# A capacity search on one core: the first search's comparisons and counts in two parts, and full-width weights for the counts of 63 candidates

### What is the reference?

```
logits = x @ w_gate
order = np.argsort(-logits.flatten())
for idx in order:
    tok, e = idx // E, idx % E
    if assigned[tok] >= 0 or counts[e] >= cap: continue
    assigned[tok] = e; counts[e] += 1
for e in range(E):
    h = np.maximum(x[assigned == e] @ w1[e], 0.0)
    out[assigned == e] = h @ w2[e]
```

### What was edited?

Three things. In phase 0 the comparison is issued as two instructions, slots 0 to 15 and slots 16 to 30, each with its own signal, and the count waits for the first before its first matmul and for the second before its seventeenth. In the other phases the comparison stays in one piece (ALL). The count's weights are, in phases 2 to 6, always 128 columns wide (LOADED): with 63 candidates each weight load takes its slot's 63 columns and the 65 that lie behind them, and the sums of those extra columns land in rows of p_search that nothing reads. Since the last slots then read up to 65 elements beyond what a comparison of 63 candidates writes, one memset in phase 1 fills 128 elements there. The 128-candidate rounds had 128 columns before, and the 31-candidate rounds keep 31.

```diff
+ALL = range(0, SLOTS),
+LOADED = 2 ** 7
...
             def offer(p, k):
...
-                dve.tensor_tensor(reach(n), wide(free(p)[:, :], n),
-                                  cand[:, 0:n].unsqueeze(1).broadcast_to([P, SLOTS, n]), ALU.is_ge).then_inc(s_reach, 1)
+                for part in (HALVES if p == 0 else ALL):
+                    at = slice(part[0], part[-1] + 1)
+                    dve.tensor_tensor(reach(n)[:, at, :], free(p)[:, at].unsqueeze(2).broadcast_to([P, len(part), n]),
+                                      cand[:, 0:n].unsqueeze(1).broadcast_to([P, len(part), n]), ALU.is_ge
+                                      ).then_inc(s_reach, 1)
...
                 if p == 1:
+                    step(dve.memset(reach_all[:, SLOTS * cands(CLOSE, 0):SLOTS * cands(CLOSE, 0) + LOADED], 0.0))
...
             def count(p, k):
                 n = cands(p, k)
-                pe.wait_ge(s_reach, ASKED[p] + k + 1)
+                width = n if p < CLOSE else LOADED
                 for i in range(SLOTS):
-                    ins = pe.matmul(p_c[0:n, :], reach(n)[:, i, :], takers[:, i, :], start=(i == 0),
-                                    stop=(i == SLOTS - 1))
+                    if p == 0 and i in (HALVES[0][0], HALVES[1][0]):
+                        pe.wait_ge(s_reach, 2 * k + (1 if i == 0 else 2))
+                    if p > 0 and i == 0:
+                        pe.wait_ge(s_reach, len(FAR) + ASKED[p] + k + 1)
+                    ins = pe.matmul(p_c[0:width, :], reach_all[:, i * n:i * n + width], takers[:, i, :],
+                                    start=(i == 0), stop=(i == SLOTS - 1))
                 ins.then_inc(s_count, 1)
```

### What does the profiler show before the change?

The page is one execution under the profiler, slowest core; times in us unless marked ns, Lnnn a source line. Parts: engine busy times, 40 slices in busy tenths (PEclk is TensorE's granted clock), DMA queues, the critical chain, the costliest instruction groups (busy, mean ns, idle before and its releaser), DMA issues. The chain is left out here.

```text
span 845.3 us, 17721 instructions
## 1 busy us (share of the span) xinstructions
PE 806.9 (95%) x6188; PEld 594.5 (70%) x6189; DVE 459.2 (54%) x1243; ACT 319.8 (38%) x810; POOL 149.9 (18%) x147
## 2 busy tenths in 40 slices
PE   8999999979999999999999992799999999999996
PEld 7888888867788777877788772756565665656653
DVE  7899999935333333333333336747768576764000
ACT  3787877744443444334433440011121212112120
POOL 5124333420000000000000000104251322402201
PEclk9999999999999999999999995799999999999999
DMA  8478885227656565567564530325334150527100
GB/s 274 139 241 318 280 266 194 76 80 256 218 170 238 177 234 170 184 223 242 171 209 179 177 103 10 103 76 187 106 120 158 48 187 19 187 96 278 48 10 30
DMA packets 62448, 137.02 MB, mean 162 GB/s; under 512 B 4712, under 2 KB 36848, under 8 KB 62384
## 3 DMA queue, kind: packets, MB, share of 16 engines
q1 hardware_dynamic: 47552, 101.45, 34.7%
q0 software_dynamic: 6912, 23.75, 8.1%
q10 hardware_dynamic: 7920, 10.99, 4.1%
HBM read 117.48 MB, written 18.69 MB: 161 GB/s over the span
## 5 line engine op out<-in xcount | busy, mean ns | idle before, releaser
L1476 PE MATMUL p_o<-w2s,hid_t 128*128 (+1 forms) x432 | 158.3, 502 | 0.0
L1461 PEld LDWEIGHTS p_h<-x_t,w1s 128*128 128x128 f32 x1248 | 145.5, 192 | 6.9
L1461 PE MATMUL p_h<-x_t,w1s 128*128 128x128 f32 x1248 | 147.8, 275 | 0.0
L1941 PE MATMUL p_gh<-g_t,w1s 128*128 128x384 f32 x384 | 132.8, 494 | 0.0
L1957 PE MATMUL p_go<-w2s,g_hid 128*128 128x384 f32 x384 | 131.6, 489 | 0.0
L1476 PEld LDWEIGHTS p_o<-w2s,hid_t 128*128 128x128 f32 x432 | 76.6, 192 | 42.4 <-issue 6.8
L1941 PEld LDWEIGHTS p_gh<-g_t,w1s 128*128 128x128 f32 x384 | 70.0, 190 | 45.7 <-issue 6.1
L1957 PEld LDWEIGHTS p_go<-w2s,g_hid 128*128 128x128 f32 x384 | 70.3, 190 | 42.2
L1308 ACT ACTIVATE hid_t<-p_h 128x512 f32<-128x512 f32 x52 | 31.0, 597 | 179.6 <-PE p_h L1461 179.6
L1651 POOL DMA_INDIRECT g_in<-y_rows,table x24 | 29.6, 1232 | 254.3 <-DVE table L1807 249.4
L1690 ACT ACTIVATE g_hid<-p_gh 128x384 f32<-128x384 f32 x64 | 31.4, 490 | 112.8 <-PE p_gh L1941 112.8
(11 more groups left out here) (269 smaller groups left out, 1139.8 us busy)
## 6 DMA issues: line engine op xcount, KB each, us to landing
w1s<-in_w SPq DMA_DIRECT2D x28, 1536.0 KB, 6.5
kr_t<-in_kr_t SPq DMA_DIRECT2D x24, 512.0 KB, 4.4
w1s<-in_w1b SPq DMA_DIRECT2D x8, 1536.0 KB, 7.3
w2s<-in_w2b SPq DMA_DIRECT2D x8, 1536.0 KB, 10.3
w2s<-in_w POOLq DMA_DIRECT2D x12, 768.0 KB, 6.6
w_pad<-in_w_t SPq DMA_DIRECT2D x24, 256.0 KB, 3.8
v_pad<-in_v_pad SPq DMA_DIRECT2D x24, 256.0 KB, 5.6
y_rows<-y_row ACTq DMA_DIRECT2D x27, 192.0 KB, 1.9
```

The source lines that it names most:

```text
L1461: ins = pe.matmul(p_h[g][:, m, :], w1s[:, q, a, f:f + P], x_t[:, q, a, :], start=(a == 0), stop=(a == KD - 1))
L1476: ins = pe.matmul(p_o[:, :], hid_t[:, m, :], w2s[:, bass.ds(half, 1), m, :].rearrange("p o n -> p (o n)"), start=(m == 0), stop=(m == KF - 1))
L1941: ins = pe.matmul(p_h[n % 3][:, :], w1s[:, p % 2, a, m * P:(m + 1) * P], x_t[:, a, :], start=(a == 0), stop=(a == KD - 1))
```

### What were the times without the change?

| What | Value |
|---|---|
| median of three runs | 847.75 us (847.07 to 849.08) |
| the profiled execution, its own time | 847.66 us |
| span of its trace | 845.3 us |
| PE (TensorE matmul) busy | 806.9 us, 95% |
| PEld (weight load) busy | 594.5 us, 70% |
| DVE (VectorE) busy | 459.2 us, 54% |
| ACT (ScalarE) busy | 319.8 us, 38% |
| POOL (GpSimd) busy | 149.9 us, 18% |
| mean granted TensorE clock | 0.978 of full speed |

### What happened to the run time?

New time over old: 0.9962, so close to no change.

The changed kernel took 844.46 us, the median of six runs (843.67 to 845.09), against 847.67 for six runs of the kernel before on the same chip (846.59 to 849.08). The ratio is 0.9962, with a 95% interval of 0.9949 to 0.9974: faster by 0.26 to 0.51%. The forecast of 844.8 us, in a range of 843.5 to 847.5, held; its terms did so less well than their sum, as the stages show.

The account below looks back on a forecast made before the run. Phase 0 was bound by TensorE and VectorE taking turns, everything from the first product by TensorE; -1.33 - 1.60 = -2.93 us gave 844.8 us from the median of 847.75, range 843.5 to 847.5.

Parts of the forecast that it names:

- Part A: Phase 0, four rounds: two comparisons and two waits hide the first 16 matmuls; gain 0.25 + 3 x 0.36 = 1.33 us.
- the rival by which the split gives nothing: Phase 0: second wait or comparison eats the gain, or it is lost before the first product; 846.1 us, chance 0.08.
- What carries it on: Phase 0 to first product: weights, gathers and dummy matmuls move with VectorE's chain; 0.56 us of cover remains before count(1, 0).
- The clock: Dummy matmuls before count(1, 0): a relatively later clock rise could slow some; put at 0, up to 0.5 us in range.
- Part B: Five counts of 63 candidates, phases 2 to 6: 128-column weights save 0.32 us each, 1.60 us in all.
- The unknown start: 128-column loads starting 126 bytes apart, odd element every other slot: 25 ns pace assumed; column by column would cost +5.2 us.
- The rivals by which odd starts cost something: Five counts: new loads lose the fast pace, 851.6 us, or are no faster than 63 columns, 846.4; chance 0.12 each.
- The first rival: Five counts: odd starts make 128-column loads lose the fast pace, +5.2 us; 851.6 us in total, chance 0.12.
- No new wait: Phase 2, count(2, 0): VectorE's comparison ends 1.2 us before the count, so the shorter count adds no wait.
- 0.32 of its 1.3 us margin goes: Third gather for expert 1, behind count(2, 0): landing at 586.3, needed at 587.61; the shorter count takes 0.32 us of that.

Follow-up runs that it names:

- The kernel with one wait: The kernel with only phase 0's split, changed so TensorE waits for both comparisons before its first matmul; 846.48 us against 847.75, ratio 0.9989.
- the second trace: The changed kernel profiled once more without any edit; 844.22 us against 848.45 for the kernel before, ratio 0.9951.

### Why was the prediction right, point by point?

**Part A.** Forecast 1.33 us, measured 1.34 (17.86 to 16.52), and 1.35 alone. The price of two parts was 0.08 us a round, measured 0.07. A full round gained 0.36 in the forecast and 0.37 in the trace, round 0 0.25 and 0.26, for the reason given: own is late next. Round 1 came close to the same limit, its filled 0.08 us behind VectorE's memset of the tile named before (L1840). The kernel with one wait shows that the hidden matmuls are all of the gain, and the kernel with the split alone that the gain stands by itself; the rival by which the split gives nothing falls.

**What carries it on.** The forecast said nothing takes it back before the first product: 19.38 and 19.37 us. The clock, at zero with up to 0.5 us in the range, cost nothing in the two traces of the changed kernel and 0.60 us in one run of another. That it cost nothing is the luck of these executions, and the reserve was about the right size.

**Part B.** The mechanism was right and the size too small: forecast 5 x 0.32 = 1.60 us, measured 5 x 0.42 = 2.12. The step at fault is the price read as the difference of two pieces of the chain of waits, 1.09 less 0.77. Such a piece begins at the modelled end of the product's matmul before and ends at the modelled end of the count's last matmul. So it has the late entry and the slower pace in it (0.09 and 0.22 us, which is the 0.32 but for 0.01), and it lacks the exit: the product's matmul behind the count starts beneath that modelled end, and is 0.10 us later behind 63 columns. The distance between the product loads on both sides of a count has all three, and the trace of the kernel before showed it. Its loads around count(3, 1), a count of 128 candidates that waits for nothing:

```profile
628.02 0.51 PEld L1941 LDWEIGHTS p_gh<-g_t,w1s 128*128 128x128 f32 x2
628.66 0.10 PEld L1895 LDWEIGHTS p_search<-takers,reach 128*128 128x128 bf16 x1
628.99 0.83 PEld L1895 LDWEIGHTS p_search<-takers,reach 128*128 128x128 bf16 x30 [0.23 <-issue]
629.74 0.30 PEld L1941 LDWEIGHTS p_gh<-g_t,w1s 128*128 128x128 f32 x2
```

Product loads follow each other every 0.32 us. From the last one before the count to the first behind it, that is 629.74 - (628.02 + 0.32) = 1.40 us here, and 620.32 - (617.85 + 0.64) = 1.83 around the count of 63 candidates shown above: 0.43 us, the measured gain but for rounding.

**The unknown start.** The forecast took the 25 ns pace for 128 columns 126 bytes apart, and that is what 30 loads in 0.83 us are. The rivals by which odd starts cost something fall. The first rival's price, column by column, is real all the same: 127 columns at 59 ns make the kernel slower than the one before, by 2.96 us in the products (5 x 0.59), where that rival had 5.2 from its 66 ns.

**No new wait.** "0.32 of its 1.3 us margin goes" was wrong in its margin, twice. It took 587.61, where the chain's piece begins, for the moment of need, and the loads that need the gather start earlier (timeline of PEld in the kernel before):

```profile
587.30 0.40 PEld L1928 LDWEIGHTS p_gx<-ident,g_in 128*128 128x128 f32 x3 [0.31 <-issue]
```

That is 4.20 us after the issue at 583.10, and 3.78 with the shorter count, so 0.6 us beyond the median landing of 3.2 are left. And the median is no bound: this gather landed after 4.2 us in one trace and 4.7 in another. TensorE then stands some 0.36 us, of which 0.20 comes back at the next count. It cost 0.14 us in the changed kernel's first trace. Whether the shorter count makes it more frequent stays open; nine of the ten traces with wide counts, the one of 127 columns among them, ran without it, and one of the three with counts of 63 columns had it.

**The total.** -2.93 was forecast and -3.33 us is what the two stages moved (-3.44 in the second trace): Part B gave 0.52 more than forecast, and the wait took 0.14 in the first. The medians differ by 3.21 and the two first spans by 2.8. The start of the second layer, which differs by up to 4 us from run to run, is larger than what the forecast missed.

### What carries over to other kernels?

A count, sum or permutation by many small bf16 matmuls wants weights of the full 128 columns, even if half of them are not needed. Of the widths tried here (31, 63, 127 and 128), 128 was faster per load than 63 and 127 and as fast as 31, and it was without the late entry and exit of 31 and 63. Where two engines take turns, a hand-over in two halves gave back 0.37 us of a shorter step of 1.00, until some side work on the first engine is late next. Price an inserted step by the distance of its neighbours' starts, with and without it, and a transfer's margin by the latest landing of that same transfer over several runs, not by the median of all.

### What did the runs show of the hardware that was not expected?

- A narrow count pays at both ends beside its pace: 63 and 31 columns enter about 0.09 us later behind a running f32 matmul and leave 0.1 us later than 128 columns do, although 31 go at the same 25 ns. 127 columns enter like 128. Where between 63 and 127 that turns was not tried.
- GpSimd's gather instruction is drawn out while a VectorE comparison runs. With the comparison from 580.58 to 582.78 it ended at 583.60, 0.82 us after it; in the changed kernel the comparison ran from 579.02 to 581.22 and the gather instruction ended at 582.03, 0.81 us after it. In the thirteen traces 78 gather instructions begin while a comparison runs, and each ends 0.81 to 0.84 us after it; the 81 that meet no VectorE instruction take 0.94 to 0.98, and the 75 that have begun when the comparison starts take 0.94 to 0.99. The Trainium skill, Advanced Engine Details and Errata, section Miscellaneous Facts, has the Pool engine share a read and a write interface with VectorE and conflict with instructions of two SBUF inputs, which reach is. The rows agree where the comparison came first; where the gather instruction did, neither was longer. That the shared interface is the cause no run here shows.
- The granted clock came back to its upper level 22.5 to 28.7 us into the second layer, after the same kind of work in all thirteen traces. The latest of these cost 0.60 us before the first product, against another run of the same kernel in which it rose after 24.6 us.
